# Standing the parts of y and of the output one behind each product instead of in blocks

### What is the reference?

```python
qn = q / (norm(q, axis=1) + 1e-6);  kn = k / (norm(k, axis=1) + 1e-6)   # q, k, v: 1 x 6016 x 256
a = softmax(kn.T @ qn / tau)                                            # 256 x 256
x = v @ a                                                               # 6016 x 256
h = x @ w_in;  y = maximum(0.01 * h, h) @ w_out                         # d_ff 2048
out = (sigmoid(y @ w_gate) * (y @ w_val)) @ w_out2                      # d_ff 1536
```

### What was edited?

The same parts are issued, but each stands alone behind one product. In an h group that had two blocks behind its fourth product and two behind its last, the eight parts stand one behind each of the seven products, the last two both behind the seventh. In the h groups with index 6 and 7 the four parts stand behind products two to five. In a gate or value group, which had one block (two parts) behind the fourth and one behind the last product (the gate's carry the first two blocks of the value group before, the value's the other two), the parts stand behind the second, fourth, fifth and seventh product.

```diff
-            def y_block(p, k, b):
+            def y_part(p, k, b, c):
                 group = ("h", p, k)
...
                 pe.wait_ge(g_split, 4 * (HG * p + k) + b + 1)
+                mm = y_term(group, b, c, k == 0 and b < 2, False)
+                if c == CB - 1:
+                    mm.then_inc(y_mm, 1)
+
+            def y_block(p, k, b):
                 for c in range(CB):
-                    mm = y_term(group, b, c, k == 0 and b < 2, False)
-                mm.then_inc(y_mm, 1)
+                    y_part(p, k, b, c)
...
                 for k in range(2 if p == 0 else 1, HG):
-                    group_first(("h", p, k))
-                    if k < HG - 1:
-                        y_block(p, k - 1, 0)
-                        y_block(p, k - 1, 1)
+
+                    if k < HG - 2:
+                        parts = [(k - 1, b, c) for b in range(4) for c in range(CB)]
+                    elif k == HG - 2:
+                        parts = [None] + [(k - 1, b, c) for b in (0, 1) for c in range(CB)]
                     else:
-                        y_block(p, k - 2, 2)
-                        y_block(p, k - 2, 3)
-                    group_last(("h", p, k))
-                    if k < HG - 2:
-                        y_block(p, k - 1, 2)
-                        y_block(p, k - 1, 3)
+                        parts = [None] + [(k - 2, b, c) for b in (2, 3) for c in range(CB)]
+                    for m in range(7):
+                        group_product(("h", p, k), m)
+                        for part in parts[m:m + 1] if m < 6 else parts[m:]:
+                            if part:
+                                y_part(p, *part)
                 y_last(p)
                 for j in range(GG):
                     ending = p == LAST and j == GG - 1
-                    group_first(("gate", p, j))
-                    if j > 0:
-                        o_block(p, j - 1, 0)
-                    group_last(("gate", p, j))
-                    if j > 0:
-                        o_block(p, j - 1, 1)
-                    group_first(("value", p, j))
-                    if j > 0 and not ending:
-                        o_block(p, j - 1, 2)
-                    group_last(("value", p, j))
+
+                    for group, blocks_of in ((("gate", p, j), (0, 1)), (("value", p, j), (2, 3))):
+                        parts = [(b, c) for b in blocks_of for c in range(CB)]
+                        for m in range(7):
+                            group_product(group, m)
+                            if j > 0 and m in (1, 3, 4, 6) and not (ending and group[0] == "value"):
+                                o_part(p, j - 1, *parts[(1, 3, 4, 6).index(m)])
                     if ending:
                         o_block(p, j - 1, 2)
-                    if j > 0:
                         o_block(p, j - 1, 3)
```

More of the change, by code:

```diff
@@ L1212, in y_term @@
                                g_block(group, b, 0), g_block(group, b, 1), start, stop)
-            def y_block(p, k, b):
+            def y_part(p, k, b, c):
                 group = ("h", p, k)
-                if k == 0 and b == 0:
+                if k == 0 and b == 0 and c == 0:
                     if p == 0:
@@ L1221, in y_block @@
                         pe.wait_ge(out_second, 2 * p)
-                if p == 0 and b == 0:
+                if p == 0 and b == 0 and c == 0:
                     pe.wait_ge(piece_lo, k + 1)
                 pe.wait_ge(g_split, 4 * (HG * p + k) + b + 1)
+                mm = y_term(group, b, c, k == 0 and b < 2, False)
+                if c == CB - 1:
+                    mm.then_inc(y_mm, 1)
+            def y_block(p, k, b):
                 for c in range(CB):
-                    mm = y_term(group, b, c, k == 0 and b < 2, False)
-                mm.then_inc(y_mm, 1)
+                    y_part(p, k, b, c)
             def y_last(p):
@@ L1250, in o_term, with o_part, o_block @@
                                g_block(group, b, 0), g_block(group, b, 1), start, stop)
-            def o_block(p, j, b):
+            def o_part(p, j, b, c):
                 group = ("value", p, j)
-                if j == 0 and b == 0:
+                if j == 0 and b == 0 and c == 0:
                     pe.wait_ge(y_split_dve, len(Y_DVE) * (p + 1))
-                if p == 0 and b == 0:
+                if p == 0 and b == 0 and c == 0:
                     pe.wait_ge(piece_lo, HG + j + 1)
                 pe.wait_ge(p_split, 4 * (GG * p + j) + b + 1)
+                mm = o_term(group, b, c, j == 0 and b < 2, False)
+                if c == CB - 1:
+                    mm.then_inc(o_mm, 1)
+            def o_block(p, j, b):
                 for c in range(CB):
-                    mm = o_term(group, b, c, j == 0 and b < 2, False)
-                mm.then_inc(o_mm, 1)
+                    o_part(p, j, b, c)
             def o_last(p):
```

### Where does the old version spend its time?

How to read it: one execution, slowest core, us unless ns; L and a number is a source line. 1 busy time by engine, 2 the same in 40 slices (tenths; PEclk the granted TensorE clock), 3 DMA queues, 4 the chain that set the end, 5 groups by cost and what they waited for, 6 DMA issues and landing times.

```text
span 1119.4 us, 13856 instructions
## 1 busy us (share of the span) xinstructions
PE 1094.5 (98%) x4888; PEld 900.4 (80%) x4888; DVE 855.6 (76%) x1245; ACT 575.1 (51%) x995; POOL 179.5 (16%) x172
## 2 busy tenths in 40 slices
PE   9999899999999999999999999999999999999998
PEld 8978677878887788887778887778888788898897
DVE  6898779996568887667888666898666888766876
ACT  8886655545454444554444554444555444555443
POOL 6343217520002110002210002120000311000000
PEclk9999899999999999999999999999999999999999
DMA  8733533554133333323333423333423333422430
GB/s 324 259 118 129 182 122 128 170 197 131 72 136 108 123 131 100 115 97 130 129 123 108 136 73 130 132 104 128 136 92 107 132 106 125 137 102 97 135 129 33
DMA packets 30437, 144.55 MB, mean 129 GB/s; under 512 B 3232, under 2 KB 4256, under 8 KB 30368
## 3 DMA queue, kind: packets, MB, share of 16 engines
q1 hardware_dynamic: 30368, 143.67, 37.0%
HBM read 119.14 MB, written 24.51 MB: 128 GB/s over the span
## 4 chain that ended last, share of the span: by engine, by line
PE 81%; DVE 11%; ACT 4%; issue 2%; POOL 0%; DMA 0%; DVEq 0%; POOLq 0%; SPq 0%; ACTq 0%
PE ps L1064 26%; PE ps L1066 25%; PE ps L1065 25%; DVE second L896 2%; PE ps L1090 2%; DVE u L851 2%; DVE u L845 2%; ACT s L557 1%; DVE gp L901 1%; ACT ring L650 1%; DVE blocks L857 1%; ACT blocks L594 1%; DVE ring L919 1%; ACT blocks L606 1%; PE ps L1086 0%
## 5 line engine op out<-in xcount | busy, mean ns | idle before, releaser
L1064 PE MATMUL ps<-yx,ring 128*128 128x512 f32 (+1 forms) x504 | 200.5, 398 | 12.2 <-ACT blocks L606 3.6
L1066 PE MATMUL ps<-yx,ring 128*128 128x512 f32 (+1 forms) x504 | 194.5, 386 | 0.0
L1065 PE MATMUL ps<-yx,ring 128*128 128x512 f32 (+1 forms) x504 | 194.3, 386 | 0.0
L884 DVE TENSOR_TENSOR gp<-blocks,gp 128x512 fp32r<-128x512 f32 (+1 forms) x192 | 130.8, 682 | 76.0 <-ACT blocks L594 74.6
L612 ACT ACTIVATE gp<-second 128x512 fp32r<-128x512 f32 (+1 forms) x144 | 88.9, 624 | 167.2 <-DVE second L896 165.9
L588 ACT ACTIVATE gp<-blocks 128x512 fp32r<-128x512 f32 (+1 forms) x144 | 89.0, 618 | 139.8 <-DVE blocks L857 118.8
L1064 PE MATMUL ps<-gp,wo_hi 128*128 128x512 f32 (+1 forms) x384 | 148.8, 387 | 0.5 <-DVE gp L884 0.3
L1065 PE MATMUL ps<-gp,wo_lo 128*128 128x512 f32 (+1 forms) x384 | 148.0, 385 | 0.0
L1066 PE MATMUL ps<-gp,wo_hi 128*128 128x512 f32 (+1 forms) x384 | 147.9, 385 | 0.0
L1064 PE MATMUL ps<-vx,ring 128*128 128x512 f32 (+1 forms) x336 | 132.1, 393 | 5.6 <-ACT blocks L594 5.0
L1064 PEld LDWEIGHTS ps<-yx,ring 128*128 128x128 f32 x504 | 94.5, 187 | 50.6 <-issue 14.5
(11 more groups left out here) (130 smaller groups left out, 1784.3 us busy)
## 6 DMA issues: line engine op xcount, KB each, us to landing
ring<-weight_slots SPq DMA_DIRECT2D x100, 896.0 KB, 4.6
weight_slots<-ring SPq DMA_DIRECT2D x20, 896.0 KB, 4.3
kq<-in_kq_dram SPq DMA_DIRECT2D x23, 512.0 KB, 5.2
v_raw<-in_v_dram SPq DMA_DIRECT2D x10, 512.0 KB, 4.9
out_dram<-second SPq DMA_DIRECT2D x5, 1024.0 KB, 8.9
piece<-in_w_out_dram SPq DMA_DIRECT2D x14, 256.0 KB, 3.4
w_in_raw<-in_w_in_dram SPq DMA_DIRECT2D x2, 1024.0 KB, 11.8
raw_gate<-in_w_gv_dram SPq DMA_DIRECT2D x6, 256.0 KB, 4.4
```

Source lines behind the costliest of these rows:

```text
L884: nc.vector.tensor_tensor(g_block(group, b, 1), block_tile(group, b), g_block(group, b, 0).bitcast(F32), ALU.subtract).then_inc(g_split, 1)
L1064: nc.tensor.matmul(acc, w_h, x_h, start=start, stop=False, skip_group_check=more)
L1065: nc.tensor.matmul(acc, w_l, x_h, start=False, stop=False, skip_group_check=more)
L1066: return nc.tensor.matmul(acc, w_h, x_l, start=False, stop=stop, skip_group_check=more)
```

### How fast was the old version?

| | |
|---|---|
| median of 3 runs | 1120.7 us (1119.15 to 1121.48) |
| profiled execution, its own time | 1121.23 us |
| its span | 1119.4 us, 13856 instructions |
| TensorE matmuls busy | 1094.5 us (98%), 4888 of them |
| VectorE busy | 855.6 us (76%) |
| ScalarE busy | 575.1 us (51%) |
| GpSimd busy | 179.5 us (16%) |
| granted TensorE clock, mean | 0.997 |

### What was predicted before the run?

TensorE was taken to bound the kernel, so only its waits and cadence can move. Pair 0's 4 to 5 us, less 1.5 us taken back, plus 1.5 us in later pairs gave about +4 us: 1124.3 us, range 1119.5 to 1129.

### What happened to the run time?

Slower: a run takes 1.1% more time than it did.

The changed kernel takes 1133.25 us (median of 4 runs, 1132.17 to 1134.01) against 1120.7 us: a ratio of 1.0114, 95% interval 1.0101 to 1.0126. It is slower, on the forecast side, but by 12.6 us where about 3.6 were forecast, and above the range.

A forecast was written before the change was run, and what follows sets the result against it.

The forecast's parts named there:

- the forecast side: Whole kernel: slower, at a chance of 0.58, against 0.27 for within 0.2% and 0.15 for faster.
- About eight places, at 0.1 to 0.3 us, 1.5 us in the later pairs: Later pairs' gate and value groups: waits for the first low half where GpSimd runs beside it, adding 1.5 us.
- the other distances hardly change: Gate and value groups: distances from one product to the product needing its eviction hardly change; no size given.
- 0.8 to 1.0 us, five times in pair 0, 1.5 us back: Pair 0: first output part waits for its low half, 4 to 5 us; 1.5 us back for sigmoid and addition waits replaced.
- Nothing in the h groups: h groups: no change expected, since the parts read halves finished a group earlier.
- the place where the first wait would show: First output part, behind the gate's second product: waits for VectorE's low half, 0.8 to 1.0 us each in pair 0.

### Why the change cost 12.6 us, and where the prediction was wrong

**The main cause.** Of the 12.0 us between the two traces 9.8 lie in the gate stages of pairs 0 to 4 (counted from 0), 1.3 in the h groups of pair 0 and 1.5 in slightly slower matmuls of the last pair; 0.7 came back ahead of them. The value group's last product came 0.68 us later, and with it VectorE's chain to everything that TensorE waits for next: with the value groups alone spread the kernel already lost 5.9 us. Behind the value group's last product VectorE makes the last addition and then the low half that the next output part reads. The change put that product 0.68 us later and the part that reads the low half 1.36 us earlier, which halves the room. Before, six matmuls of parts and four gate products stood between (18 matmuls, 4.08 us); now one part and two gate products do (9 matmuls, 2.04 us). What VectorE needs is about 0.2 us to start, 0.61 for the addition and 0.69 for a low half, 1.5 us. But beside GpSimd's split of the next pair's v the first low half takes 1.7 us, together 2.5, and the part starts 0.5 us late; the trace has such delays of 0.5 us in 8 of the 12 rounds (a value group and the gate group behind it) of pairs 1 to 3 in which GpSimd runs there. With the value's last product put back ahead of one part (12 matmuls, 2.72 us of room) the kernel took 1125.25 us instead of 1133.25, and the gate stages of pairs 0 to 4 lost 0.2 to 0.4 us each where they had lost 1.5 to 2.3. With GpSimd's split moved to another place and the new order kept, it took 1121.31 us.

**The loss is a late VectorE, not a badly placed part.** With the first output part alone put back behind the gate's fourth product the kernel still took 1129.82 us: the wait moved on to the next meeting with VectorE's chain, the sigmoid's (22 waits, 9.0 us). With the value groups alone spread, and every part of the gate groups where it was before, it took 1127.09 against 1121.21 us, and the wait stood at the third addition (15 waits, 6.6 us). The common term is the value's last product, 0.68 us later.

**How much of it is GpSimd.** Moving its split to an earlier place took 11.9 us from the changed kernel but also about 7 from the kernel before. The new order therefore costs about 7 us without the collision and 12.6 with it: the collision's own growth is some 5 us (4.8 us between the traces, in pairs 1 to 4), and the lost room costs pair 0 and the second gate group of each pair, where no GpSimd is needed to make VectorE late.

**"About eight places, at 0.1 to 0.3 us, 1.5 us in the later pairs": the step that failed.** The gate stages of pairs 1 to 4 lost 7.9 us. The forecast took the 2.38 us that two low halves needed beside GpSimd in the old trace and moved it by 0.68 us unchanged. In pair 2, where the three places with the full collision can be compared, VectorE was 0.2 to 0.3 us ahead of GpSimd in the old trace; in the new one GpSimd was 0.1 to 0.4 us ahead, and the two low halves took up to 3.44 us. The price of a collision was read from the old order of arrival, which the change reversed. The count was off too: GpSimd runs there in 16 rounds of pairs 1 to 4, not 8, and the first part came 6.1 us late in them in all. The forecast also missed the second gate group of each pair: the value group ahead of it has no parts behind it, so the first part waited there too, 0.3 us delay each, without GpSimd. And it charged the later last product to that part alone, as it held that the other distances hardly change; with the part put back the kernel was still 9.2 us slower than before.

**"0.8 to 1.0 us, five times in pair 0, 1.5 us back": the mechanism right, the sum too high.** Five waits came, 0.7 to 1.7 us, 5.3 us of idle time. With the hidden 0.16 us of each they delayed TensorE by 6.1 us. They replaced the sigmoid's and the additions' waits of that stretch, which had delayed it by 3.7 us, and the gate stage of pair 0 as a whole lost only 1.8 us. The forecast had taken back 1.5 us for such waits.

**"Nothing in the h groups": right for pairs 1 to 5, wrong for pair 0.** The forecast held that the parts read halves finished a group earlier. With the h groups alone spread the kernel took 1123.35 against 1120.6 us, 2.0 us of it in pair 0 by its trace. In pair 0 ScalarE has the weight split and three pieces to copy between the first and the second block of a group, as its lines in the changed kernel show, with the wait of the next group's first product:

```profile
108.53 0.94 ACT L650 ACTIVATE ring<-raw 128x896 fp32r<-128x896 f32 x1
...
109.38 1.65 ACT L636 ACTIVATE w_hi<-piece 128x512 fp32r<-128x512 f32 x3
110.94 0.57 ACT L588 ACTIVATE gp<-ps 128x512 fp32r<-128x512 f32 x1
111.41 0.58 ACT L594 ACTIVATE blocks<-ps 128x512 f32<-128x512 f32 x1
...
112.14 0.47 PE L1064 MATMUL ps<-vx,ring 128*128 128x512 f32 x1 [1.16 <-ACT blocks L594]
```

This chain begins when the group's fourth product is added up, and the spread parts moved that product from 33 to 24 matmuls (7.5 to 5.4 us) ahead of the next group's first. The wait was 0.57 and 0.77 us before and 0.9 to 1.2 us, three times, after. A second wait grew as well: the last y parts of pair 0 wait for a low half (L884) that is made late, 1.03 us where it was 0.03 before. I had counted distances for the gate and value groups and not these. That the shorter room is the cause is argued from the lines; I did not run it apart from the rest of the h groups.

**Rightly forecast:** that TensorE bounds the kernel and only waits can move, the side, and the place where the first wait would show.

**Left open:** in the last pair (448 columns) three matmuls take 0.62 us in the changed kernel's gate stage and 0.608 before, about 1.5 us in its 132 products and parts, with no wait beside it. The kernel with only the h groups spread shows 0.62 too, though its gate stage is that of before, and the other experiments show 0.608. The order of the gate stage is not the reason; what is, I did not find, and with one trace of each kernel it is not shown whether it belongs to the kernel or to the execution.

### What carries over to other kernels?

When work is moved between two operations of the bounding engine, count for each chain that leaves it and comes back the matmuls from the producer to the first reader, before and after, and compare that room with what the other engines do in it. Filling every gap evenly takes the room from the longest chain. Where two other engines collide in that room, ask who arrives first after the move, since a fraction of a microsecond decides which of them pays. And a late engine is late wherever it is met next: moving the reader that waits only moves the wait.

### What did the runs show of the hardware?

A VectorE operation with both inputs in SBUF and one with an input in PSUM fare differently beside GpSimd. In the kernel with the split moved, additions from PSUM took 0.69 us while GpSimd was running (536.59 and 537.38 within 535.81 to 538.35), as they do alone. The low halves and the sigmoid product, from SBUF alone, took 0.69 us without GpSimd and up to 1.78 us with it. The product's group in the kernel before and after:

```profile
L896 DVE TENSOR_TENSOR second<-second,blocks 128x512 f32<-128x512 f32 (+1 forms) x108 | 85.6, 797 | 3.7
L896 DVE TENSOR_TENSOR second<-ps,blocks 128x512 f32<-128x512 f32 (+1 forms) x36 | 24.3, 676 | 1.9 <-PE ps L1066 1.9
```

```profile
L896 DVE TENSOR_TENSOR second<-second,blocks 128x512 f32<-128x512 f32 (+1 forms) x108 | 72.7, 678 | 3.7
L896 DVE TENSOR_TENSOR second<-ps,blocks 128x512 f32<-128x512 f32 (+1 forms) x36 | 24.2, 672 | 0.0
```

The same product from PSUM stays at 676 and 672 ns; from SBUF it falls from 797 to 678 when the change shifts the collision to the low halves (823 to 871 ns). VectorE's busy time fell by 5.6 us in all while the kernel became slower. The Trainium skill's page "SBUF — State Buffer", section "Who interferes with whom", says that a VectorE instruction with two SBUF inputs contends with a GpSimd instruction that reads SBUF; of VectorE instructions in a two-port mode it adds that whoever issues first gets the shared pair for the whole instruction and the other blocks. The trace agrees with the first and shows the second for an addition with two SBUF inputs: GpSimd's split alone takes 1.29 us, and beginning at 560.00 it would end at 561.29; the low half that began at 560.10 was done about 0.6 us after that.

In pair 0 TensorE once waits 3.7 us for ScalarE, in the kernel before and after alike, and behind that wait its matmuls start 0.43 us apart instead of 0.23: the granted clock there is 0.50 of full speed, the lower level of 1.2 GHz. In the trace of before 12 matmuls start at that distance and in that of after 6, a difference of about 1.1 us, so the h groups of pair 0 lost nearer 2.4 us than the 1.3 that the two traces differ by.
